# Attention and two gated layers on one core: order of casts, stores of the later x, and loads of x for the second half

## What was changed

1. In the quad after a stage's last event, ScalarE does the operand casts 5 and 6 of the last chunk before its copy to `p1`; before, they came after it.
2. The blocks of `later` lie in other slots (`LATER_AT`), so that each of `p1`, `u2`, `u4`, `sig`, `tmp` waits for another block's store. Four of the last chunk's stores are issued before the loads of the late weights, the last two inside quad 0. GpSimd makes T1 of the last chunk ahead of the last early sums.
3. x for super 1 is loaded in quad 26, one operand (three chunks, 672 KB) after each product, in place of half a chunk at a time in quads 27 and 28. Its casts start in quad 27: four ahead of `p1`, then one a product. The partial results of quad 27 are loaded before its weights.

```diff
-LATER_AT = {J_B11: (0, 7), J_T2: (1, 1), J_T1: (2, 2), J_T3: (3, 8), J_B21: (4, 4), J_B22: (5, 5), J_T4: (6, 6)}
+LATER_AT = {J_B11: (0, 2), J_T1: (1, 1), J_T2: (3, 3), J_T3: (4, 6), J_B22: (5, 5), J_B21: (7, 7), J_T4: (8, 8)}
+LAST_STORES = (J_T1, J_B22, J_T2, J_T3, J_B21, J_T4)
+LAST_MADE = 2
...
-X_LOADS = {(K_OUT21, 0): (0, 0), (K_OUT21, 2): (0, 1), (K_OUT21, 4): (1, 0),
-           (K_OUT21 + 1, 0): (1, 1), (K_OUT21 + 1, 2): (2, 0), (K_OUT21 + 1, 4): (2, 1)}
-X_CASTS = {(K_OUT21, 5): 1, (K_OUT21, 6): 2}
-X_CASTS.update({(K_OUT21 + 1, i): 1 + i % 2 for i in range(PROD)})
-X_CASTS.update({(K_OUT21 + 2, i): 1 + int(i < 1) for i in range(PROD)})
+X_QUAD = K_OUT21 - 1
+X_CASTS = {(K_OUT21, 0): 4}
+X_CASTS.update({(K_OUT21, i): 1 for i in range(1, PROD)})
+X_CASTS.update({(K_OUT21 + 1, i): 1 for i in range(1, PROD)})
+X_CASTS.update({(K_OUT21 + 2, i): 1 for i in range(PROD - 2)})
...
-            def load_x(c, half):
-                some = slice(0, 4) if half == 0 else slice(4, PROD)
-                for j in range(PROD):
-                    sp.wait_ge(x_stored[j], 16 * (c + 1))
-                sp.dma_start(a_whole[:, some, c, :],
-                             x_store[c, some, :, :].rearrange("n p f -> p n f")).then_inc(x_loaded[c][half], 16)
+            def load_x(j):
+                sp.wait_ge(prod_done, PROD * X_QUAD + j + 1)
+                sp.wait_ge(x_stored[j], 16 * KCH)
+                sp.dma_start(a_whole[:, j, :, :],
+                             x_store[:, j, :, :].rearrange("c p f -> p c f")).then_inc(x_loaded[j], 16)
...
+            for j in LAST_STORES[:2]:
+                store_x(KCH - 1, j)
             store_sum(ALL_PAIRS - 1)
+            for j in LAST_STORES[2:-LAST_MADE]:
+                store_x(KCH - 1, j)
...
             load_late(0)
-            for c, j in later_stores(ALL_PAIRS):
-                store_x(c, j)
             for q in range(ALL_QUADS):
                 kind, g, f = kind_of(q)
+                if q % QUADS == K_OUT21:
+                    for slot in (3, 0, 1, 2):
+                        load_part(q, slot)
...
+                    if m == 1:
+                        for j in LAST_STORES[-LAST_MADE:]:
+                            store_x(KCH - 1, j)
...
-                    if (q, i) in X_LOADS:
-                        load_x(*X_LOADS[q, i])
+                    if q == X_QUAD:
+                        load_x(i)
...
             for g in range(ALL_PAIRS):
-                early_sums(g)
+                if g < ALL_PAIRS - 1:
+                    early_sums(g)
...
-            if x_split(ALL_PAIRS - 1) is not None:
-                x_lo(*x_split(ALL_PAIRS - 1))
-            for which in range(1, 4):
-                later_difference(KCH - 1, which)
+            early_sums(ALL_PAIRS - 1)
+            later_difference(KCH - 1, 1)
+            later_difference(KCH - 1, 2)
+            x_lo(*x_split(ALL_PAIRS - 1))
+            later_difference(KCH - 1, 3)
...
+                    if i == 0 and urgent:
+                        operand_hi(made, 5)
+                        operand_hi(made, 6)
+                    if q == K_OUT21 and i == 0:
+                        for _ in range(X_CASTS[q, i]):
+                            operand_hi(*loaded.pop(0))
                     if i == 0:
                         take_p1(q)
-                    if made is not None and urgent and i < 2:
-                        operand_hi(made, 5 + i)
-                    elif made is not None and i == 1:
+                    if made is not None and i == 1 and not urgent:
                         operand_hi(made, 3)
                         operand_hi(made, 4)
...
-                    dve.wait_ge(x_stored[J_T2], 16 * KCH)
-                    dve.wait_ge(later_t_done, 4 * KCH)
+                    dve.wait_ge(x_stored[J_T1], 16 * KCH)
+                    dve.wait_ge(later_t_done, 4 * (KCH - 1) + 3)
                 dve.wait_ge(p1_taken, q + 1)
                 dve.wait_ge(prod_done, PROD * q + 2)
                 nc.vector.tensor_tensor(u2[:, :], bank(q, 1), p1[:, :], ALU.add).then_inc(u2_done, 1)
...
-                    dve.wait_ge(x_stored[J_T1], 16 * KCH)
+                    dve.wait_ge(x_stored[J_B11], 16 * (KCH - 1))
                 nc.vector.tensor_tensor(u4[:, :], bank(q, 2), u2[:, :], ALU.add).then_inc(u4_done, 1)
...
+                if q == K_OUT21:
+                    left += [(KCH * STAGES + c, n) for c in range(KCH) for n in range(PROD)]
+                    some_of_left(X_CASTS[q, 0])
                 add_u2(q)
-                some_of_left(1)
+                if q != K_OUT21:
+                    some_of_left(1)
                 add_u4(q)
...
-                if q == K_OUT21:
-                    left += [(KCH * STAGES + c, n) for c in range(KCH) for n in range(PROD)]
-                    some_of_left(2)
-                elif q == K_OUT21 + 1:
-                    some_of_left(3)
+                if q in (K_OUT21, K_OUT21 + 1):
+                    some_of_left(2 if q == K_OUT21 else 1)
                 elif e is None:
                     some_of_left(len(left))
```

More of the change, by code:

```diff
@@ L293, in build @@
         out_stored = [sem(f"out_stored{i}") for i in range(4)]
-        x_loaded = [[sem(f"x_loaded{c}_{i}") for i in range(2)] for c in range(KCH)]
+        x_loaded = [sem(f"x_loaded{j}") for j in range(PROD)]
         t_done = sem("t_done")
@@ L370, in operand_made @@
             if stage == STAGES:
-                return x_loaded[c][int(j >= 4)], 16
+                return x_loaded[j], 16
             if j in (J_T1, J_T2, J_T3, J_T4):
@@ L431, in store_x @@
                     sp.wait_ge(later_t_done, 4 * c + (J_T1, J_T2, J_T3, J_T4).index(j) + 1)
+                if c > 0:
+                    sp.wait_ge(x_stored[j], 16 * c)
                 sp.dma_start(x_store[c, j, :, :], x_later(c, j)).then_inc(x_stored[j], 16)
@@ L514, in _ @@
                     store_sum(g - 1)
+            assert sorted(later_stores(ALL_PAIRS)) == sorted((KCH - 1, j) for j in LAST_STORES)
+            for j in LAST_STORES[:2]:
+                store_x(KCH - 1, j)
             store_sum(ALL_PAIRS - 1)
+            for j in LAST_STORES[2:-LAST_MADE]:
+                store_x(KCH - 1, j)
             sp.wait_ge(value_done, STEPS)
@@ L537, in _ @@
                         load_late(late + LATE_RAWS)
-                    if kind == "out" and i == 0:
+                    if kind == "out" and g > 0 and i == 0:
                         load_part(q, 3)
                         load_part(q, 0)
-                    if kind == "out" and i == 1:
+                    if kind == "out" and g > 0 and i == 1:
                         load_part(q, 1)
                         load_part(q, 2)
-                    if (q, i) in X_LOADS:
-                        load_x(*X_LOADS[q, i])
+                    if q == X_QUAD:
+                        load_x(i)
                     if kind in ("part", "out"):
@@ L787, in take_c11 @@
                     else:
-                        act.wait_ge(x_stored[J_T3], 16 * KCH)
+                        act.wait_ge(x_stored[J_T2], 16 * KCH)
                         act.wait_ge(later_t_done, 4 * KCH)
@@ L858, in _ @@
                             operand_hi(e, n)
-                    for _ in range(X_CASTS.get((q, i), 0)):
+                    for _ in range(X_CASTS.get((q, i), 0) if (q, i) != (K_OUT21, 0) else 0):
                         operand_hi(*loaded.pop(0))
@@ L972, in sig_free @@
                 elif kind == "max" and g == 0 and n == 0:
-                    dve.wait_ge(x_stored[{1: J_B21, 2: J_B22, 3: J_T4}[slot]], 16 * KCH)
+                    dve.wait_ge(x_stored[{1: J_T3, 2: J_B22, 3: J_T3}[slot]], 16 * (KCH - int(slot == 3)))
                 elif kind == "gate" and q % QUADS == K_GV1:
@@ L991, in tmp_free @@
                     if q == 1:
-                        dve.wait_ge(x_stored[J_T3 if n == 2 else J_B11], 16 * KCH)
+                        dve.wait_ge(x_stored[J_T4 if n == 2 else J_B21], 16 * KCH)
+                        dve.wait_ge(later_t_done, 4 * KCH)
                     dve.wait_ge(max_done, 8 * (s * KCH + g) + 4 * (third - 1) + int(n == 3))
```

## The program it belongs to

```python
def _attn_ref(q, k, v, cap):            # 4 batches, 12 heads, 448 positions, 64 wide
    scores = scale * np.matmul(q, k.transpose(0, 1, 3, 2))
    scores = cap * np.tanh(scores / cap)
    scores = scores - np.max(scores, axis=-1, keepdims=True)
    attn = np.exp(scores)
    attn = attn / (np.sum(attn, axis=-1, keepdims=True) + 1e-09)
    return np.matmul(attn, v)

def _moe_ref(x, w1, w2, w3, w_out):      # x 1792x768, all weights 768x768
    h = np.maximum(np.maximum(x @ w1, x @ w2), x @ w3)
    return h @ w_out

def _moe2_ref(x, w_gate, w_val, w_out):  # 768 to 1536, w_out 1536 to 768
    gate = x @ w_gate
    silu = gate * (1.0 / (1.0 + np.exp(-gate)))
    return silu * (x @ w_val) @ w_out
```

## The kernel as it stood

| what | value |
| --- | --- |
| median of 3 runs | 1011.06 us (1009.4 to 1013.61) |
| profiled execution | 1015.35 us, span 1013.6 us |
| PE busy (share of span) | 983.7 us (97%) |
| DVE, ACT, POOL busy | 744.4, 529.2, 646.9 us |
| first matmul of quad 0 | 220.1 us |
| granted clock, mean | 0.996 of full speed |

### Its profile

The page is one execution under the profiler, slowest core; times in us unless marked ns, Lnnn a source line. Parts: engine busy times, 40 slices in busy tenths (PEclk is TensorE's granted clock), DMA queues, the critical chain, the costliest instruction groups (busy, mean ns, idle before and its releaser), DMA issues. The chain is left out here.

```text
span 1013.6 us, 14141 instructions
## 1 busy us (share of the span) xinstructions
PE 983.7 (97%) x4668; PEld 825.4 (81%) x4668; DVE 744.4 (73%) x935; ACT 529.2 (52%) x950; POOL 646.9 (64%) x592
## 2 busy tenths in 40 slices
PE   7999999998999999999999989999999999999998
PEld 4555555467999898998999978999989899899987
DVE  4999999883768698886268868466479788338884
ACT  6898998852434464554345445344255553434530
POOL 4358789688899476665556544675555765656651
PEclk9999999999999999999999999999999999999999
DMA  5888898977765343334633388433332433643345
GB/s 169 260 279 288 279 305 301 291 264 243 227 203 168 97 118 102 109 105 134 185 109 109 94 291 300 125 108 109 109 107 81 133 108 88 198 146 110 108 143 171
DMA packets 125641, 174.16 MB, mean 172 GB/s; under 512 B 14209, under 2 KB 122497, under 8 KB 125569
## 3 DMA queue, kind: packets, MB, share of 16 engines
q1 hardware_dynamic: 125568, 173.26, 55.0%
HBM read 133.79 MB, written 39.42 MB: 171 GB/s over the span
## 5 line engine op out<-in xcount | busy, mean ns | idle before, releaser
L595 POOL TENSOR_TENSOR w_lo<-whole,w_hi 128x384 fp32r<-128x384 f32 x420 | 470.7, 1143 | 275.0 <-ACT w_hi L753 274.8
L702 PE MATMUL acc<-a_hi,w_hi 128*128 128x448 f32 x882 | 324.0, 367 | 6.5 <-DVE u L1038 6.5
L702 PE MATMUL acc<-a_lo,w_hi 128*128 128x448 f32 x882 | 323.4, 367 | 0.0
L702 PE MATMUL acc<-a_hi,w_lo 128*128 128x448 f32 x882 | 323.3, 367 | 0.0
L753 ACT ACTIVATE w_hi<-whole 128x384 fp32r<-128x384 f32 x420 | 201.3, 515 | 90.5 <-DMA whole<-s_store 49.4
L702 PEld LDWEIGHTS acc<-a_hi,w_hi 128*128 128x128 f32 x882 | 166.3, 189 | 21.7 <-DVE u L1038 7.6
L702 PEld LDWEIGHTS acc<-a_lo,w_hi 128*128 128x128 f32 x882 | 166.3, 189 | 13.4
L702 PEld LDWEIGHTS acc<-a_hi,w_lo 128*128 128x128 f32 x882 | 166.3, 189 | 13.4
L702 PE MATMUL acc<-b_hi,w_hi 128*128 128x448 f32 x378 | 139.9, 370 | 8.8 <-DVE u L1038 5.3
L654 PE MATMUL acc<-prob,v_one 128*128 128x448 f32 (+1 forms) x384 | 143.3, 564 | 0.4
L560 POOL TENSOR_TENSOR raw_w<-raw_w 128x384 f32<-128x384 f32 x96 | 100.5, 1047 | 67.4 <-DMA raw_w<-w_in 61.7
(11 more groups left out here) (69 smaller groups left out, 984.7 us busy)
## 6 DMA issues: line engine op xcount, KB each, us to landing
whole<-s_store SPq DMA_DIRECT2D x240, 192.0 KB, 2.4
whole<-w_in SPq DMA_DIRECT2D x180, 192.0 KB, 2.4
raw_w<-w_in SPq DMA_DIRECT2D x24, 768.0 KB, 7.0
s_store<-raw_w SPq DMA_DIRECT2D x24, 768.0 KB, 8.5
qk_raw<-qk_in SPq DMA_DIRECT2D x24, 480.0 KB, 6.0
part_store<-sig SPq DMA_DIRECT2D x24, 224.0 KB, 2.9
sig<-part_store SPq DMA_DIRECT2D x24, 224.0 KB, 3.6
out<-sig SPq DMA_DIRECT2D x24, 224.0 KB, 3.0
```

Of the source, the lines that this page charges most:

```text
L595: nc.gpsimd.tensor_tensor(w_lo[:, n % RING, :], whole[:, n % RING, :], w_hi[:, n % RING, :].bitcast(F32), ALU.subtract).then_inc(w_lo_done, 1)
L702: last = nc.tensor.matmul(bank(q, BANK_OF[i]), w[:, n % RING, cols], m[:, i, c, :], start=(i < 4 and c == 0 and t == 0), stop=(c == KCH - ...
```

## Forecast, written ahead of the run

From 220 us on TensorE bounds the kernel, so only idle time between its matmuls can be won: 5.0 + 4.9 + 5.2 = 15.1 us, or 996 us. Likeliest was 996.5 us, range 992 to 1003.

## Timing with the edit

Faster: a run takes 1.1% less time than it did.

The changed kernel is 1.1% faster: ratio 0.989 with a 95% interval of 0.9868 to 0.9913, so 1010.95 us before became about 999.8 us. The plain medians of 20 executions each lie closer, 1004.58 and 1010.95 us, and so do the means, 1006.9 and 1012.3 us, because the ratio leaves out executions over 1.5% above the fastest, which are seven of the changed kernel and none of the kernel before. The change does not shed them, so its gain over all executions is the difference of the means, 5.4 us, give or take 4 us. The profiled execution took 1004.49 us, span 1002.7 us, clock 0.998.

What follows compares the result with a forecast made beforehand.

Steps and rivals of the forecast that it cites:

- three sources: TensorE idle time to be won: 5.0 us in quad 0, 4.9 at stage starts, 5.2 in quads 28 to 30.
- Quad 0: u2 waits for T1's earlier store, not a late block's, so u4 is ready before product 5; all 5.0 us go.
- Stage starts: With both casts ahead of p1, seven starts lose their wait for u4, 4.9 us; quad 27 keeps its wait.
- Loads of x in quad 26: Quads 28 to 30: x fills an empty DMA stretch, weights come in time; 5.2 of 6.0 us won.
- The other side that the forecast named: x loads delay quads 27 and 28's weights; ScalarE holds p1 and last casts: some 20 us, 1016 us; slower 0.02.

## Looking back

### Why the prediction was right, and where its sum was off

The forecast was 996.5 us, 15.1 us less, from three sources. Measured is 1.1% less, 11.1 us (8.8 to 13.3 us by the interval), about 999.8 us. The direction and two of the three sources hold; the third was mis-sized. Some luck is in the closeness: time that the forecast did not count in quad 0 and at the stage starts made up for part of what the third source failed to give. And the forecast has no place for the long executions: the plain median and mean of the changed kernel, 1004.6 and 1006.9 us, lie above its range of 992 to 1003 us.

**Quad 0: forecast 5.0 us, right in kind.** TensorE waited 5.2 us there, because u2's buffer held a block whose store left late, and 1.5 us of half clock followed (matmuls 0.37 us apart, at a granted clock of 1.2 GHz), which the forecast did not count. With the new slots and store order both are gone in all six traces that have them. But the stores and the late loads now meet a TensorE that does not pause, weights arrive later against it, and ScalarE, which takes its list in order, has its copy to p1 of quad 1 behind their casts: a wait of 0.6 to 1.9 us in six traces. With this part alone the kernel took 0.9964 of the time before (0.9932 to 0.9995), 3.6 us less.

**Stage starts: forecast 4.9 us, right and a little low.** The forecast said that VectorE's last subtractions wait for two casts that stand behind p1. With nothing but those casts moved, all eight waits of 0.9 us went and two of 0.25 us came; the kernel took 0.9954 of the time before (0.9915 to 0.9993), 4.7 us less. Seven starts measured 6.1 us by the matmul starts, not 4.9 us. Quad 27, which the forecast left out, lost most of its wait too.

**Loads of x in quad 26: forecast 5.2 us, the step that failed.** The forecast read a full DMA queue and assumed that with weights in time nothing else held quads 28 to 30. In the trace after the change the waits there were 3.9 us in place of 5.0 us, with 1.7 us of half clock behind them as before; with x loaded and cast as before, and the rest changed, the ratio was 0.991 against 0.989 and 0.9913 with the whole change, so this part brought nothing measurable, and the traces show about 1 us of the 5.2 us. What was missed is VectorE. The change puts four more subtractions ahead of u2 in quad 27. Beside the x loads weights took up to 8.6 us to land in place of 2.4 us, six of them then landed within 3.8 us, and GpSimd did ten subtractions in a row, where before it did four and then sat idle for 4.3 us; that the x loads bunched the weights was not tried by itself. VectorE was busy 12.90 of 13 us; three of its subtractions took 3.32 us where four took 2.23 us with GpSimd idle; so u4 of quad 28 was late. Moving the four early casts and subtractions behind p1 and u2 cut the wait from 3.9 to 2.3 us and removed the half clock, though the time, 0.9918 of the time before, shows no gain from it; that the rest is GpSimd's row was read from the timelines and not tried by itself. The other side that the forecast named, p1 behind late weights, did not set a wait there.

**What the sum could not hold: the spacing.** In the first trace after the change 1,971 matmuls, all from the wait in quad 28 to the end, were 0.2067 us apart in place of 0.2027 us, which took back 7.9 us; before it was 422 matmuls and 1.7 us. The same kernel profiled again had 1,086. This spreads the times of both kernels, and nothing here shows that it moves their medians apart.

**A new risk that the forecast did not see.** In two of six traces with the new order of stores (one of the other four had GpSimd's sums cut), and in none of the two without it, the first max of quad 1 took about 17 us and ended with GpSimd's unbroken row of instructions, and TensorE lost 8.6 to 8.9 us and 1.7 to 1.9 us of half clock. Both such executions were long, 1013.6 and 1014.5 us. Under "SBUF: two separate sides" the Trainium skill's page "SBUF — State Buffer" says that a VectorE instruction with two SBUF inputs and a GpSimd one hold a shared pair of ports by an exclusive lock, the loser blocked for the whole instruction. The traces agree as to which instruction is hit (0.61 us with an operand in PSUM). They do not show what makes it so long: VectorE stayed out for sixteen GpSimd instructions or more in these two, but in the other six traces GpSimd's row ran without a gap past the same max too, and it took 0.76 to 1.33 us. An unbroken row is therefore not enough, and what decides is open. With some of GpSimd's sums cut to 8 columns no such execution was seen in six; that is few, and the row was still unbroken at the max. Two traces of six against none of two do not show either that the new order of stores is to blame; that seven of twenty executions were over 1.5% above the fastest after the change and none before makes it likely.

**The main cause of the measured gain** is therefore idle time of TensorE taken away in two places, 5.2 us in quad 0 with its half clock and 6.1 us at seven stage starts, less about 1.3 us given back in quad 1; alone, the first part was worth 3.6 us and the second 4.7 us, each give or take 3 to 4 us (by the plain means of all executions 3.1 and 2.4 us). With the long executions counted, the whole change was worth 5.4 us on average. The x loads, meant as a third, mostly turned a wait for DMA into a wait for VectorE.

### What to carry to other kernels

When a wait ends on a full queue, count the work of the next engine in that stretch before booking the wait as won: VectorE had 12.90 of 13 us to do in the stretch that the x loads were to free, and its instructions on SBUF alone took about twice as long beside a busy GpSimd. Look also at how many executions are long, and not only at the typical one: here that halves the gain. A cast that a later consumer needs belongs ahead of a copy that must wait anyway: that one swap took away eight waits. Where an in-order engine is freed of a pause, look for what used that pause to catch up.

### What the runs showed of the hardware

- Matmuls of 128x128 by 448 columns ran at one of two spacings, 0.2027 or 0.2067 us, at a granted clock of 1.00. Between two waits of TensorE the spacing never changed; every change inside the quads, in eight traces, fell on a wait, of 0.14 us as well as of 5 us, and most waits did not change it. Of 57 stretches of over 40 matmuls between waits of over 0.2 us, 12 had the longer one. With few waits one draw holds for long: 1,971 matmuls, 7.9 us. Under "Back-to-back issue gap" the Trainium skill's page "TensorE: Matmul & The Clock Gate" has columns / 2.4 GHz + 2.5 ns for a matmul by itself, an estimate of 189 ns here, and for a sustained stream one spacing to a column count, about 81 ns for 128 columns and 131 ns for 512; both spacings measured here are longer than any of these. What decides between the two was not found.
- A VectorE instruction of 128x448 with both inputs in SBUF took 0.61 to 0.63 us with GpSimd idle and 0.62 to 1.48 us, median 1.43 us, with GpSimd busy throughout; one such instruction took 16.8 and 17.1 us in two executions. With an input in PSUM it took 0.61 to 0.63 us beside GpSimd as well.
- Each of the seven waits of 3.9 us or more was followed within 5 us by some 6 to 9 matmuls 0.37 us apart (granted clock at 1.2 GHz), 1.4 to 1.9 us lost; of the five waits of 2.2 to 2.7 us three were followed by this and two were not.
